# Rational network on one core: two sets of quotient and reciprocal scratch, reordered steps, last pair by columns

**Profiler page.** The page is one execution under the profiler, slowest core; times in us unless marked ns, Lnnn a source line. Parts: engine busy times, 40 slices in busy tenths (PEclk is TensorE's granted clock), DMA queues, the critical chain, the costliest instruction groups (busy, mean ns, idle before and its releaser), DMA issues.

```text
span 1230.3 us, 19308 instructions
## 1 busy us (share of the span) xinstructions
PE 1141.4 (93%) x6205; PEld 937.2 (76%) x6206; DVE 708.3 (58%) x1355; ACT 582.3 (47%) x1041; POOL 257.8 (21%) x184
## 2 busy tenths in 40 slices
PE   5999899569999999999998999999999999999995
PEld 4777677458888888888876877877877887787784
DVE  5788788621111111111146986886786786796874
ACT  5767667312222222222235654564664555555562
POOL 1101201252527726743610001001001001000101
PEclk9999999779999999999998999999999999999998
DMA  9987841184648848855831001001001001000000
GB/s 187 306 197 189 217 114 54 57 282 145 225 160 268 287 162 275 282 167 199 307 122 45 1 26 45 1 1 69 0 0 69 0 0 61 9 0 9 26 1 35
DMA packets 138137, 141.46 MB, mean 115 GB/s; under 512 B 100448, under 2 KB 100448, under 8 KB 137056
## 3 DMA queue, kind: packets, MB, share of 16 engines
q0 software_dynamic: 27584, 92.48, 21.8%
q1 hardware_dynamic: 110496, 48.26, 15.8%
HBM read 117.65 MB, written 23.32 MB: 115 GB/s over the span
## 4 chain that ended last, share of the span: by engine, by line
PE 55%; DVE 30%; issue 7%; ACT 5%; DMA 1%; POOL 0%; POOLq 0%; DVEq 0%; SPq 0%; ACTq 0%
PE bank L945 13%; PE bank L947 13%; PE bank L946 13%; DVE poly L1484 4%; DVE quot L1479 4%; DVE poly L1482 4%; DVE poly L1494 4%; DVE quot L1491 4%; ACT rec L709 3%; DVE gfull L1497 3%; PE bank L833 3%; PE bank L796 3%; PE bank L809 2%; DVE gl L1503 2%; PE bank L976 2%
## 5 line engine op out<-in xcount | busy, mean ns | idle before, releaser
L945 PE MATMUL bank<-w_hi,gh 128*128 128x512 f32 x384 | 155.5, 405 | 17.7 <-DVE gl L1503 17.6
L439 POOL TENSOR_TENSOR w_lo<-stage,w_hi 128x2048 fp32r<-128x2048 f32 x32 | 147.3, 4604 | 54.8 <-issue 17.8
L946 PE MATMUL bank<-w_lo,gh 128*128 128x512 f32 x384 | 153.1, 399 | 0.0
L947 PE MATMUL bank<-w_hi,gl 128*128 128x512 f32 x384 | 152.7, 398 | 0.0
L945 PE MATMUL bank<-x2Th,w_hi 128*128 128x512 f32 x384 | 149.6, 390 | 1.3 <-ACT ybuf L664 0.7
L947 PE MATMUL bank<-x2Th,w_lo 128*128 128x512 f32 x384 | 149.4, 389 | 0.0
L946 PE MATMUL bank<-x2Tl,w_hi 128*128 128x512 f32 x384 | 149.4, 389 | 0.0
L708 ACT ACTIVATE quot<-bank,coef 128x1024 f32<-128x1024 f32 x48 | 53.6, 1117 | 201.2 <-DVE gfull L1497 140.1
L556 POOL DMA_INDIRECT out_dram<-stage,ids x24 | 28.9, 1202 | 559.3 <-ACT stage L736 464.0
L1479 DVE SCALAR_TENSOR_TENSOR quot<-rec,coef,quot 128x1024 f32<-128x1024 f32 x48 | 61.6, 1284 | 129.5 <-ACT rec L709 129.5
L1402 DVE TENSOR_TENSOR hTl<-bank,hTh 128x512 fp32r<-128x512 f32 x62 | 39.9, 686 | 151.8 <-ACT hTh L669 151.8
(11 more groups left out here) (194 smaller groups left out, 2364.6 us busy)
## 6 DMA issues: line engine op xcount, KB each, us to landing
w_hi<-in_moe_w_dram POOLq DMA_DIRECT2D x32, 1024.0 KB, 5.9
stage<-in_moe_w_dram POOLq DMA_DIRECT2D x32, 1024.0 KB, 8.2
xg<-routed_x SPq DMA_DIRECT2D x31, 256.0 KB, 2.7
routed_y<-ybuf SPq DMA_DIRECT2D x31, 256.0 KB, 5.1
x<-routed_y SPq DMA_DIRECT2D x6, 1056.0 KB, 5.1
kraw<-in_k_dram SPq DMA_DIRECT2D x24, 256.0 KB, 4.9
qraw<-in_q_dram SPq DMA_DIRECT2D x24, 256.0 KB, 4.7
vraw<-in_v_dram SPq DMA_DIRECT2D x24, 256.0 KB, 5.1
```

The source lines that it names most:

```text
L439: pool.tensor_tensor(w_lo[:, at:at + CH], stage[:, c % 2, :], w_hi[:, at:at + CH].bitcast(F32), ALU.subtract).then_inc(chunk_ready, 1)
L945: pe.matmul(dst, lhs_hi, rhs_hi, start=first, stop=False)
L946: pe.matmul(dst, lhs_hi, rhs_lo, start=False, stop=False)
L947: return pe.matmul(dst, lhs_lo, rhs_hi, start=False, stop=last)
```

**Old kernel.**

| what | number |
| --- | --- |
| time, median of 3 (lowest to highest) | 1230.85 us (1229.81 to 1232.09) |
| the profiled execution, its time and its span | 1231.86 us, 1230.3 us |
| PE busy over the span; VectorE; ScalarE | 93%; 58%; 47% |
| start to start of two neighbouring matmuls, middle of a group (935.04, 935.27) | 0.23 us (15 of them in 3.40 us) |
| from VectorE's first step of a group's pair to that of the next group (853.71, 948.86) | 95.15 us |
| granted clock, 853 to 922 us (middle of a group) | 1.00 |
| granted clock, 922 to 949 us (its end, the next one's start) | 0.94 |
| 8 transposes of turn_x2 | 1.03 us |
| ScalarE's steps of a pair: Abs, Square, Identity, gh copy, Ln, Exp | 1.12, 1.02, 1.21, 1.06, 1.16, 1.06 us |
| VectorE's seven steps of a pair (lines 1479, 1482, 1484, 1503, 1491, 1494, 1497) | 1.28, 1.22, 1.28, 1.22, 1.22, 1.28, 1.23 us |
| last matmul starts; span ends | 1220.76; 1230.3 us |

**Task.**

```python
def _moe2_ref(x, w_in, w_out, a, b):        # x: 3072 x 512
    h = x @ w_in                            # 512 x 2048
    h2 = h * h
    h3 = h2 * h
    P = a[0] + a[1] * h + a[2] * h2 + a[3] * h3
    Q = 1.0 + np.abs(b[0]) * np.abs(h) + np.abs(b[1]) * h2
    g = P / (Q + 1e-06)
    return (g @ w_out).astype(np.float32)   # 2048 x 512
```

**Patch.**

`quot` and `rec` become two tiles each, used in turn by even and odd pairs; the product, until now in `gfull`, is written over `quot`. ScalarE's first steps of a pair (`hidden`) wait for the low part of the pair two before (`g_lo`) and no longer for the product of the pair before; that wait moves to the step that writes `poly` (`linear`), which comes after the high-part copy of the pair before. At the turn from one group to the next, Ln and Exp go ahead of both copies of the transposed tokens, and VectorE takes both low parts between its first Newton step and the two last steps. The last pair of a group is taken down token block by token block, 6 matmuls each, where it went over the hidden rows twice. The gate is multiplied in four instructions, one for each token block, instead of one.

```diff
--- before.py
+++ after.py
@@ -155,19 +155,21 @@
         hTh = over("hTh", [P, FB, P], F32R)
         hTl = over("hTl", [P, FB, P], F32R)
         early = free[1]
-        ybuf = over("ybuf", [P, DM])
         x2 = over("x2", [P, G, RW])
         x2Th = over("x2Th", [P, KB, G * P], F32R)
         x2Tl = over("x2Tl", [P, KB, G * P], F32R)
         poly = over("poly", [P, 2, G * P])
-        gfull = over("gfull", [P, 2, G * P])
+        quot_b = over("quot_b", [P, 2, G * P])
+        rec_b, _ = place("rec_b", [P, 2, G * P], F32, free[1])
+        ybuf = over("ybuf", [P, DM])
 
         free = [hi1, tail0]
         gh = over("gh", [P, 2, 2, G * P], F32R)
         gl = over("gl", [P, 2, 2, G * P], F32R)
-        quot = over("quot", [P, 2, G * P])
+        quot_a = over("quot_a", [P, 2, G * P])
         assert free[1] <= early
-        rec, _ = place("rec", [P, 2, G * P], F32, tables0)
+        rec_a, _ = place("rec_a", [P, 2, G * P], F32, tables0)
+        quot, rec = (quot_a, quot_b), (rec_a, rec_b)
         obuf = stage
 
 
@@ -702,20 +704,28 @@
 
                 r, n = p % 2, g * PAIRS + p
                 act.wait_ge(h2_ps, n + 1)
+                if p >= 2 or later(g):
+
+                    act.wait_ge(g_lo, n - 1)
+                elif p == 1:
+                    act.wait_ge(y_out, 32 * MT)
+                act.activation(quot[r][:, :, :], pair_ps[r], ACT.Abs, scale=coef[:, 4:5])
+                act.activation(rec[r][:, :, :], pair_ps[r], ACT.Square).then_inc(sq_ready, 1)
+
+            def linear(g, p):
+                r, n = p % 2, g * PAIRS + p
                 if p >= 1 or later(g):
 
                     act.wait_ge(g_full, n)
-                act.activation(quot[:, :, :], pair_ps[r], ACT.Abs, scale=coef[:, 4:5])
-                act.activation(rec[:, :, :], pair_ps[r], ACT.Square).then_inc(sq_ready, 1)
                 act.activation(poly[:, :, :], pair_ps[r], ACT.Identity, scale=coef[:, 3:4], bias=coef[:, 2:3]).then_inc(lin_ready, 1)
 
             def recip(g, p):
 
-                n = g * PAIRS + p
+                r, n = p % 2, g * PAIRS + p
                 act.wait_ge(den_ready, n + 1)
-                act.activation(rec[:, :, :], quot[:, :, :], ACT.Ln, bias=coef[:, 6:7]).then_inc(ln_step, 1)
+                act.activation(rec[r][:, :, :], quot[r][:, :, :], ACT.Ln, bias=coef[:, 6:7]).then_inc(ln_step, 1)
                 act.wait_ge(ln_step, n + 1)
-                act.activation(rec[:, :, :], rec[:, :, :], ACT.Exp, scale=-1.0).then_inc(rec_ready, 1)
+                act.activation(rec[r][:, :, :], rec[r][:, :, :], ACT.Exp, scale=-1.0).then_inc(rec_ready, 1)
 
             def g_high(g, p):
                 r, n = p % 2, g * PAIRS + p
@@ -725,7 +735,7 @@
                     act.wait_ge(o_ps, G * g)
                 elif p >= 2 or later(g):
                     act.wait_ge(g_used, g * (PAIRS - 1) + max(p - 1, 0))
-                act.activation(gh[:, r, :, :], gfull[:, :, :], ACT.Copy).then_inc(g_hi, 1)
+                act.activation(gh[:, r, :, :], quot[r][:, :, :], ACT.Copy).then_inc(g_hi, 1)
 
             def outputs(g):
                 for j in (0, 2):
@@ -741,10 +751,10 @@
                     hidden(g, p)
                     if p >= 1:
                         g_high(g, p - 1)
+                    linear(g, p)
+                    recip(g, p)
                     if turning:
                         x2_high(g + 1, 0, pair_ps[0])
-                    recip(g, p)
-                    if turning:
                         x2_high(g + 1, 1, pair_ps[1])
                     if not last and p == 3:
                         gate_exp(g + 1)
@@ -1041,10 +1051,12 @@
 
                     pe.wait_ge(o_act, 2 * g)
                     pe.wait_ge(o_dve, 2 * g)
-                for i in range(2):
-                    f = 2 * p + i
-                    at = SET + f * DM
-                    for j in range(G):
+                order = [(i, j) for i in range(2) for j in range(G)]
+                if p == PAIRS - 1:
+                    order.sort(key=lambda ij: ij[1])
+                for i, j in order:
+                        f = 2 * p + i
+                        at = SET + f * DM
                         mm = three(O2_ps[j][:, :], gh[:, p % 2, i, j * P:(j + 1) * P], gl[:, p % 2, i, j * P:(j + 1) * P],
                                    w_hi[:, at:at + DM], w_lo[:, at:at + DM], f == 0, f == FB2 - 1)
                         if f == FB2 - 1:
@@ -1440,9 +1452,9 @@
                 dve.wait_ge(g_step, 3 * g + 2)
                 dve.reciprocal(gate[:, 3, :], gate[:, 2, :]).then_inc(g_step, 1)
                 dve.wait_ge(g_step, 3 * g + 3)
-                dve.tensor_tensor(x2[:, :, 0:DM], x2[:, :, 0:DM],
-                                  gate[:, 3, :].rearrange("p (j o) -> p j o", o=1).broadcast_to([P, G, DM]),
-                                  ALU.mult).then_inc(x2_scaled, 1)
+                for j in range(G):
+                    ins = dve.tensor_scalar(x2[:, j, 0:DM], x2[:, j, 0:DM], gate[:, 3, j:j + 1], None, ALU.mult)
+                ins.then_inc(x2_scaled, 1)
 
             def take_ids(g):
 
@@ -1473,34 +1485,40 @@
 
             CE = 1.0 + 1e-6
 
-            def stage_a(g, p):
+            def denominator(g, p):
                 r, n = p % 2, g * PAIRS + p
                 dve.wait_ge(sq_ready, n + 1)
-                dve.scalar_tensor_tensor(out=quot[:, :, :], in0=rec[:, :, :], scalar=coef[:, 5:6],
-                                         in1=quot[:, :, :], op0=ALU.mult, op1=ALU.add).then_inc(den_ready, 1)
+                dve.scalar_tensor_tensor(out=quot[r][:, :, :], in0=rec[r][:, :, :], scalar=coef[:, 5:6],
+                                         in1=quot[r][:, :, :], op0=ALU.mult, op1=ALU.add).then_inc(den_ready, 1)
+
+            def numerator(g, p):
+                r, n = p % 2, g * PAIRS + p
                 dve.wait_ge(lin_ready, n + 1)
                 dve.tensor_tensor(poly[:, :, :], pair_ps[r], poly[:, :, :], ALU.mult).then_inc(horner, 1)
                 dve.wait_ge(horner, n + 1)
                 dve.scalar_tensor_tensor(out=poly[:, :, :], in0=poly[:, :, :], scalar=coef[:, 1:2],
                                          in1=pair_ps[r], op0=ALU.add, op1=ALU.mult).then_inc(poly_ready, 1)
 
-            def stage_b(g, p):
+            def refine(g, p):
 
                 r, n = p % 2, g * PAIRS + p
                 dve.wait_ge(rec_ready, n + 1)
-                dve.scalar_tensor_tensor(out=quot[:, :, :], in0=quot[:, :, :], scalar=CE,
-                                         in1=rec[:, :, :], op0=ALU.add, op1=ALU.mult).then_inc(newton, 1)
+                dve.scalar_tensor_tensor(out=quot[r][:, :, :], in0=quot[r][:, :, :], scalar=CE,
+                                         in1=rec[r][:, :, :], op0=ALU.add, op1=ALU.mult).then_inc(newton, 1)
+
+            def quotient(g, p):
+                r, n = p % 2, g * PAIRS + p
                 dve.wait_ge(poly_ready, n + 1)
                 dve.scalar_tensor_tensor(out=poly[:, :, :], in0=poly[:, :, :], scalar=coef[:, 0:1],
-                                         in1=rec[:, :, :], op0=ALU.add, op1=ALU.mult).then_inc(newton, 1)
+                                         in1=rec[r][:, :, :], op0=ALU.add, op1=ALU.mult).then_inc(newton, 1)
                 dve.wait_ge(newton, 2 * n + 2)
-                dve.scalar_tensor_tensor(out=gfull[:, :, :], in0=quot[:, :, :], scalar=2.0,
+                dve.scalar_tensor_tensor(out=quot[r][:, :, :], in0=quot[r][:, :, :], scalar=2.0,
                                          in1=poly[:, :, :], op0=ALU.subtract, op1=ALU.mult).then_inc(g_full, 1)
 
-            def stage_c(g, p):
+            def g_low(g, p):
                 r, n = p % 2, g * PAIRS + p
                 dve.wait_ge(g_hi, n + 1)
-                dve.tensor_tensor(gl[:, r, :, :], gfull[:, :, :], gh[:, r, :, :].bitcast(F32), ALU.subtract).then_inc(g_lo, 1)
+                dve.tensor_tensor(gl[:, r, :, :], quot[r][:, :, :], gh[:, r, :, :].bitcast(F32), ALU.subtract).then_inc(g_lo, 1)
 
             def outputs(g):
                 for j in (1, 3):
@@ -1510,16 +1528,17 @@
             def group(g, last, again):
                 for p in range(PAIRS):
                     turning = p == PAIRS - 1 and not last
-                    stage_a(g, p)
+                    denominator(g, p)
                     if p >= 1:
-                        stage_c(g, p - 1)
+                        g_low(g, p - 1)
+                    numerator(g, p)
+                    refine(g, p)
                     if turning:
                         x2_low(g + 1, 0, pair_ps[0])
-                    stage_b(g, p)
-                    if turning:
                         x2_low(g + 1, 1, pair_ps[1])
+                    quotient(g, p)
                     if p == PAIRS - 1:
-                        stage_c(g, p)
+                        g_low(g, p)
                     if p == 0 and again:
                         outputs(g - 1)
```

**Predicted.** With two sets, TensorE alone was to bind. Turns 21 us, first group 2, end about 2 and columns 2 made 27 us less from 1230.85: 1204 us, set to 1206 us for less trust in the turns, range 1199 to 1217.

**Effect.** The edit saved 2.9% of the run time.

The changed kernel takes 1194.83 us (median of 4 runs, 1192.53 to 1196.59) where the kernel before took 1231.16 us beside it (1229.81 to 1232.09): the ratio is 0.9705, with a 95% interval of 0.9686 to 0.9724, so 3.0% less. The profiled execution took 1194.6 us, its span is 1193.0 us, its mean granted clock 0.983 (0.972 before).

The account below looks back on a forecast made before the run.

Parts of the forecast that it names:

- Main cause: Rational network: with two sets, Abs and Square run during division, the loop falls from 10.62 to about 8.8 us.
- the two are nearly even within a group, so TensorE is fed there: Within a group: loop of 10.62 us a pair against 48 matmuls needing 10.88 us; lateness shows only at the turns.
- the first group, held up by splitting weights too, gives 2 us: First group of the rational network: held up by weight splitting as well as the loop, it gains 2 us.
- 4 to 4.5 us of each of 5 turns, 21 us: Turns between groups: most of the transposes' wait, the low-part wait and most half clock go, 21 us in all.
- 2.4 - 0.9 + 1.8 + 1.6 = 4.9 us: Each turn: transposes' wait 2.4 us, of which 0.9 stay; low-part wait 1.8 us; clock of 0.94 over 27 us, 1.6 us.
- another 2 us off the sum: Whole kernel: forecast moved from 1204 to 1206 us because the turns were trusted a little less.
- the 1.8 us for a low part go: Turns: with two sets, TensorE's idle time of 1.8 us for a low part disappears.
- The strongest way to the other side: Turns: Ln, Exp and token copies ahead of the quotient make TensorE wait over 6 us, not 4.2; about 1242 us; slower 0.03.
- The end: forecast 4 us: End of the last group: about 2 us from the changed wait together with the clock, 2 us from the columns.
- The wait before the last down: End: the 3.66 us wait goes, but the last down waits some 2.4 us for its low part; saves about 2 us.
- The columns: End: three of four output blocks leave early, last store about 1.2 us after the last matmul, not 3.4; 2 us.

**Why the prediction was right in kind and wrong in size.**

The changed kernel takes 1194.8 us; 1206 us was forecast, with a range of 1199 to 1217 us. The direction and the main mechanism were right, but the gain of 36 us was forecast as 25 us. Two of its terms were too small, and one premise behind them was wrong.

**Main cause, forecast and confirmed: Abs and Square of a pair run while VectorE still divides the pair before.** With one `quot` and one `rec`, ScalarE's first two steps and VectorE's seven made a closed loop of 10.62 us for a pair. With the wait for the product of the pair before put back into the changed kernel, and nothing else, it took 1231.55 us, all of the gain lost, and the loop measured 10.64 us. Without the wait VectorE takes 8.4 to 8.8 us for a pair when it has one to take, and TensorE sets the pace: it waits 0.7 us in a group where it waited 4.2, and a group takes 89.77 us where it took 95.15. (The forecast gave VectorE 2.16 us of waiting and 8.73 us of steps; these sum to 10.89, not 10.62, because neighbouring steps overlap a little in the rows.)

**The premise that failed: "the two are nearly even within a group, so TensorE is fed there".** The forecast set the loop's 10.62 us against TensorE's 10.88 us for a pair, and looked for lateness at the turns alone. But TensorE does not deliver the pairs evenly. up(1) and up(2) of a group follow each other with no down between them, so the h of pair 2 is there 5.44 us after that of pair 1. The kernel before, last matmul of up(2) and ScalarE's Abs of pairs 1 and 2:

```profile
851.65 1.12 ACT L708 ACTIVATE quot<-bank,coef 128x1024 f32<-128x1024 f32 x1 [4.28 <-PE bank L947]
...
856.66 0.39 PE L947 MATMUL bank<-x2Th,w_lo 128*128 128x512 f32 x1
...
862.27 1.12 ACT L708 ACTIVATE quot<-bank,coef 128x1024 f32<-128x1024 f32 x1 [4.42 <-DVE gfull L1497]
```

Abs of pair 2 starts 5.2 us after its h is ready. A loop of 10.62 us gains 0.26 us a pair on a need of 10.88, so it can't make that up within the group: Abs of pair 7 is still 2.9 us late, though TensorE has itself stood still for 1.8 us in between. The same places in the changed kernel:

```profile
842.76 0.39 PE L957 MATMUL bank<-x2Th,w_lo 128*128 128x512 f32 x1
...
843.85 1.10 ACT L712 ACTIVATE quot_a<-bank,coef 128x1024 f32<-128x1024 f32 x1
...
854.06 1.12 ACT L712 ACTIVATE quot_b<-bank,coef 128x1024 f32<-128x1024 f32 x1 [1.39 <-PE bank L957]
```

Abs of pair 2 is 0.7 us late, and that of pair 3 waits for TensorE (`<-PE`). With the wait for the product put back, the lateness is 5.2 us at pair 2 and 4.5 us at pair 7 again.

**First term too small: "the first group, held up by splitting weights too, gives 2 us".** It gave 7.0. The kernel before, pair 0 and pair 1 of the first group:

```profile
659.29 1.12 ACT L708 ACTIVATE quot<-bank,coef 128x1024 f32<-128x1024 f32 x1 [3.86 <-DVE gfull L1497]
...
665.01 1.22 DVE L1503 TENSOR_TENSOR gl<-gfull,gh 128x1024 fp32r<-128x1024 f32 x1
...
666.37 0.76 PE L945 MATMUL bank<-w_hi,gh 128*128 128x512 f32 x1 [4.97 <-DVE gl L1503]
```

TensorE stood 4.97 us for pair 0's low part, and eight matmuls behind it ran at half clock. The changed kernel's trace has 0.30 us and no slow matmul at that place. The wait stood in the trace of before; I booked it to the splitting of weights, but VectorE does its next split there at 680.36 us, after the wait. In this group three pairs come close together, 5.44 and 6.25 us apart, so the loop was late by 4.2 us at pair 1 and 8.5 us at pair 2: ScalarE waited 3.86 us for pair 0's product to begin Abs of pair 1, and VectorE's low part of pair 0 stood behind pair 1's numerator. Both parts of the change act there. With all orders put back the wait was 2.88 us, with the overlap taken away 2.55 us, with both in place 0.30 us.

**Second term too small: "4 to 4.5 us of each of 5 turns, 21 us".** The five turns gave 26.6 us, 5.3 each. The parts that I had written down summed to more than I took: 2.4 - 0.9 + 1.8 + 1.6 = 4.9 us. I cut it because the half clock might stay in part. It went wholly: the granted clock is 1.00 from 820 to 910 us. And it was worth more than the 1.6 us that I had for it: 95.15 - 4.2 - 89.1 leaves 1.9 us a group for the half clock and the restart behind the two waits. The remaining wait was forecast as 0.9 us and measured 0.7. Then I took another 2 us off the sum for no term at all.

**Right result, wrong reason: "the 1.8 us for a low part go" with the two sets.** They go by the order of the steps. With the overlap kept and every order back the wait was still 1.8 us in each group, and the kernel took 1203.1 us. With only the order within a pair back (numerator ahead of the low part of the pair before) it took 1201.4 us, with only the order at the turn back 1194.5 us. The low part of pair 0 waits behind a numerator that needs pair 1's h, and TensorE's next work needs that low part. The Trainium skill, "TensorE: Matmul & The Clock Gate", opening table, states that ScalarE and VectorE take their queues strictly in order. The trace agrees: with the old order VectorE begins the low part at 845.40 us, right after the numerator, though its input was ready at 843.76.

**The two parts don't add.** Overlap with the old orders gives 27 us, the new orders without the overlap give nothing (1231.55 us), both together 36 us. Each order moves lateness to another wait: the low part comes earlier, the numerator later. Without the overlap the loop is 5.2 us late at pair 2 with either order, and TensorE pays for it in one place or another: 1.8 us for the low part and 2.4 for the transposes with the old orders, 4.9 for the transposes with the new ones. With the overlap that lateness itself falls to 0.7 us.

**The strongest way to the other side, that Ln, Exp and both token copies ahead of the quotient starve TensorE at the turns, did not occur.** Putting the turn's order back changed nothing (0.9707 against 0.9705), and the kernel has no wait for pair 7's low part except at the very end.

**The end: forecast 4 us, measured 4.9.** The wait before the last down was forecast as 2.4 us and is 2.08; that and the half clock behind the old wait gave 3.3 us where 2 were forecast. The columns were forecast at 2 us, with the last store 1.2 us after the last matmul. It is issued 1.9 us after that matmul's start, and with the rows put back the end took 1.65 us more, while nothing changed elsewhere. The gate's multiplication in four instructions takes 1.68 us instead of 2.29 on VectorE, within a group, where VectorE isn't what TensorE waits for; it was not run alone.

**What to carry to other kernels.**

When two engines hand a pair of tiles back and forth, compare the period of that loop not only with the average need of the bottleneck engine but with the shortest distance at which it delivers two tiles. A loop of 10.6 us beside a mean need of 10.9 us looks harmless; where two tiles came 5.4 us apart it fell 5 us behind, could not catch up at 0.26 us a pair, and the bottleneck paid for it at the next place where it had no reserve. Then look at each wait of the bottleneck by itself and read the queue of the engine it waits for: a finished tile's last step that stands behind a step of the next tile is late however fast the engine is, and a second set of buffers did not help it here. Book the half clock behind a wait together with the wait, and when the terms of a sum are known, don't shave the sum.

**What the runs showed of the hardware that was not expected.**

- Whether TensorE falls to half clock behind a wait isn't told by the wait's length alone. In the kernel before, waits of 2.35 to 2.52 us at each of five turns all brought it (0.42 us from matmul to matmul, for some 3 us), while 1.8 us never did. With a longer wait added to the changed kernel, 3.48 us and one of 2.94 us brought it, and a second one of 2.94 us and two of 2.97 us did not. A wait of 2.55 us in the first group, with the overlap taken away, did not. The wait of 2.08 to 2.09 us before the last down brought it in one of four traces, that with the turn's order back (granted clock 0.66 from 1177 to 1182 us). What decides there stays open.
- The times of the run with the added wait spread by 7 us between the fastest and the slowest of four, and with them the mean clock, 0.984 and 0.978; in its trace the turn with a dip took 1.4 us longer than the one without. The changed kernel without the added wait spreads by 4 us, and the one with the turn's order back by 6 us, at 0.985 and 0.981.
- At the full clock the matmuls of 512 columns follow each other at 0.2267 us, at half clock at 0.427 us: the half clock costs a factor of 1.88 here, not 2.
